# Moving the SBUF tensors behind yT by 96 bytes, in an attention and two-layer MLP kernel

## The edit

`mu` (64 bytes in each partition) is allocated right behind `yT` and no longer behind `wraw`, and a new tensor `even` of 32 bytes, which nothing uses, follows it. Every tensor from `u_hi` to `wraw` so starts 96 bytes later, and every tensor from `w_hi` on starts 32 bytes later. No instruction is added or removed. By the change's own description, the dense operands lie at 32 modulo 64 bytes before and at multiples of 256 bytes after.

```diff
@@ -104,6 +104,8 @@
             return ctx.enter_context(nc.semaphore(name))
 
         yT = sb("yT", [128, B, DC, ST])
+        mu = sb("mu", [128, 2, 2, DC])
+        even = sb("even", [128, 8])
         with ExitStack() as layers:
             u_hi, u_lo = sb("u_hi", [128, DC, 2 * CH], f32r, layers), sb("u_lo", [128, DC, 2 * CH], f32r, layers)
             h_hi, h_lo = sb("h_hi", [128, 8, CH], f32r, layers), sb("h_lo", [128, 8, CH], f32r, layers)
@@ -116,7 +118,6 @@
         as_sum = sb("as_sum", [128, 4, 512])
         kept = sb("kept", [128, 4, MOVE])
         wraw = sb("wraw", [128, 2, 1024])
-        mu = sb("mu", [128, 2, 2, DC])
 
         with ExitStack() as dense:
             w_hi = sb("w_hi", [128, 8, 512], f32r, dense)
```

## The computation

```python
def _attn_ref(q, k, v):            # B, H, S, D = 2, 8, 768, 64; block 32, window 16
    k_sum = k.reshape(B, H, nb, block, D).max(axis=3)
    v_sum = v.reshape(B, H, nb, block, D).mean(axis=3)
    scores_l = scale * np.matmul(q, k.transpose(0, 1, 3, 2))
    mask_l = np.abs(pos[:, None] - pos[None, :]) < window
    scores_s = scale * np.einsum('bhsd,bhnd->bhsn', q, k_sum) + np.log(block)
    a = softmax(concatenate([where(mask_l, scores_l, -1e9), scores_s]))
    return np.matmul(a, concatenate([v, v_sum]))

def _moe_ref(x, U, V, w_ch1, w_ch2):       # x: 2 x 768 x 512, w_ch1 512 x 2048
    u = x + (x.transpose(0, 2, 1) @ U @ V).transpose(0, 2, 1)
    return u + np.maximum(u @ w_ch1, 0.0) @ w_ch2

def _moe2_ref(x, mu_k, mu_r, w_k, w_v, w_r):   # w_k 512 x 1024, w_v 1024 x 512, w_r 512 x 512
    xk = mu_k * x + (1.0 - mu_k) * x_prev
    xr = mu_r * x + (1.0 - mu_r) * x_prev
    k = np.maximum(xk @ w_k, 0.0)
    return sigmoid(xr @ w_r) * (k * k @ w_v)
```

## Baseline

| | before |
|---|---|
| median of 3 executions | 506.25 us (505.79 to 507.12) |
| profiled execution, own time | 505.25 us |
| profiled execution, span | 503.4 us |
| DVE busy | 315.8 us (63%) |
| ACT busy | 236.8 us (47%) |
| POOL busy | 93.6 us (19%) |
| mean granted TensorE clock | 0.997 |
| HBM read, written | 36.84 MB, 3.15 MB |

### Its profile

How to read it: one execution, slowest core, us unless ns; L and a number is a source line. 1 busy time by engine, 2 the same in 40 slices (tenths; PEclk the granted TensorE clock), 3 DMA queues, 4 the chain that set the end, 5 groups by cost and what they waited for, 6 DMA issues and landing times.

```text
span 503.4 us, 9632 instructions
## 1 busy us (share of the span) xinstructions
PE 493.0 (98%) x3808; PEld 469.3 (93%) x3808; DVE 315.8 (63%) x691; ACT 236.8 (47%) x469; POOL 93.6 (19%) x117
## 2 busy tenths in 40 slices
PE   8999999999999999999999999999799999999997
PEld 6679999999999999999999999998799999999997
DVE  5776654655455255577867686787857575767653
ACT  6585531442343254263544625435827364736451
POOL 6693310301000001400000000003323140505050
PEclk9999999999999999999999999999899999999999
DMA  8999533112022021142312221320010101010101
GB/s 282 336 261 265 155 116 109 43 44 85 5 81 83 1 85 43 54 155 83 126 42 88 82 83 43 125 85 0 2 43 2 42 1 44 0 43 1 44 1 42
DMA packets 13133, 40.61 MB, mean 81 GB/s; under 512 B 1728, under 2 KB 2240, under 8 KB 13088
## 3 DMA queue, kind: packets, MB, share of 16 engines
q1 hardware_dynamic: 12656, 39.20, 24.6%
q10 hardware_dynamic: 432, 0.79, 0.4%
HBM read 36.84 MB, written 3.15 MB: 79 GB/s over the span
## 4 chain that ended last, share of the span: by engine, by line
PE 89%; DVE 4%; ACT 3%; DMA 2%; issue 1%; SPq 0%; DVEq 0%
PE ps L1200 66%; PE ps L1526 11%; PE ps L1444 9%; PE ps L1255 2%; DVE bt_sum L1090 1%; DMA wraw<-in_w 1%; PE ps L1203 1%; DMA vT<-in_vT 1%; ACT P L583 1%; DVE bt_lo L1117 1%; DVE scratch L1134 0%; ACT as_hi L701 0%; ACT bt_hi L696 0%; DVE P L845 0%; DVE vsum L835 0%
## 5 line engine op out<-in xcount | busy, mean ns | idle before, releaser
L1200 PE MATMUL ps<-h_hi,w_hi 128*128 128x384 f32 x256 | 87.2, 341 | 0.2 <-DVE yT L1049 0.2
L1200 PE MATMUL ps<-h_hi,w_lo 128*128 128x384 f32 x256 | 85.9, 335 | 0.0
L1200 PE MATMUL ps<-h_lo,w_hi 128*128 128x384 f32 x256 | 85.9, 335 | 0.0
L559 POOL TENSOR_TENSOR as_sum<-scratch 128x256 f32<-128x256 f32 x24 | 19.2, 799 | 240.8 <-DVE scratch L1134 240.8
L1200 PE MATMUL ps<-u_hi,w_hi 128*128 128x384 f32 x160 | 55.2, 345 | 0.0
L1200 PE MATMUL ps<-xk_hi,m2a_lo 128*128 128x256 f32 x192 | 54.3, 283 | 0.0
L1200 PE MATMUL ps<-xk_lo,m2a_hi 128*128 128x256 f32 x192 | 54.3, 283 | 0.0
L1200 PE MATMUL ps<-xk_hi,m2a_hi 128*128 128x256 f32 x192 | 54.3, 283 | 0.0
L1200 PE MATMUL ps<-u_hi,w_lo 128*128 128x384 f32 x160 | 53.7, 336 | 0.0
L1200 PE MATMUL ps<-u_lo,w_hi 128*128 128x384 f32 x160 | 53.7, 336 | 0.0
L1200 PEld LDWEIGHTS ps<-h_hi,w_hi 128*128 128x128 f32 x256 | 48.0, 188 | 2.0 <-issue 1.5
(11 more groups left out here) (178 smaller groups left out, 1179.1 us busy)
## 6 DMA issues: line engine op xcount, KB each, us to landing
wraw<-in_w SPq DMA_DIRECT2D x42, 512.0 KB, 3.6
vwin<-in_vw SPq DMA_DIRECT2D x7, 580.5 KB, 11.8
kT<-in_kT SPq DMA_DIRECT2D x8, 400.0 KB, 9.3
vT<-in_vT SPq DMA_DIRECT2D x8, 384.0 KB, 9.3
out<-scratch SPq DMA_DIRECT2D x11, 256.0 KB, 2.0
qt<-in_qT SPq DMA_DIRECT2D x6, 384.0 KB, 11.1
vwin<-in_vw SPq DMA_DIRECT2D x1, 387.0 KB, 8.8
qt<-in_qT ACTq DMA_DIRECT2D x1, 384.0 KB, 7.1
```

The source lines that it names most:

```text
L559: nc.gpsimd.tensor_tensor(summed_a(n), x, y, op).then_inc(a_step, 1)
L1200: return nc.tensor.matmul(o, lhsT, rhs, start=start, stop=stop)
```

## Timing with the edit

Run time stayed within half a per cent, up by 0.32%.

The changed kernel takes 507.81 us (506.70 to 508.88, 17 executions) where the kernel before takes 506.25 us (504.74 to 507.56, 17 executions): ratio 1.0032, with a 95% interval of 1.0020 to 1.0044. It is slower by about 1.6 us. The profiled executions' spans are 503.4 us before and 505.7 us after.

The account below looks back on a forecast made before the run. TensorE was taken to bound the kernel, busy for 98% of the span and 89% of the chain of waits. The sum was 506.25 - 0.2 (transfers) - 0.1 (other engines) = about 506.0 us, no change; range 503.4 to 507.8.

Parts of the forecast that it names:

- The step that failed is the first: First of three ways moved addresses could act, through TensorE's dense matmuls: moving read nothing to win, no sign of slower loads.
- other engines add next to nothing: Vector, scalar and GpSimd work: off the path but for TensorE waits of at most 2.5 us; under 0.1 us.
- the moving read has nothing to win: Dense matmuls, 256 to 384 columns: 283 to 335 ns, 0.41 ns a column, one per cycle at 2.4 GHz; no gain.
- the other 178 ns of a matmul: Rest of a 283 ns dense matmul beyond its columns: about as long as a weight load, 188 ns.
- all dense loads take 188 to 192 ns: Dense weight loads: given as the reason for seeing no sign that the start address slows them.
- that one nanosecond: Supposed saving per dense matmul if the start address slowed weight loads: 1 ns in some 2,850 is 2.9 us.
- the one group out of line: a_hi with w_lo, 48 matmuls at 299 ns: 16 x 48 = 0.8 us, at most half expected to go.
- transfers and the other engines give 0.3 us back: Transfers into SBUF in the first 60 us: perhaps 0.2 us back; vector, scalar and GpSimd work: under 0.1 us.
- operands at equal offsets colliding: Dense operands in SBUF: would cost 16 ns on some hundred matmuls, about 508 us; chance of slower 0.14.

## Looking back

### Why the prediction was wrong

The forecast was 506.0 us, no change; the measured ratio is 1.0032, 507.81 us for 506.25, 1.6 us more. The step that failed is the first: it put at nothing what the operands' addresses do to a matmul's spacing, the time from its start to the next one's.

The main cause: the move set every moving operand of the last stage at the same address modulo 256 as its weights (distance 0, where most pairs were 64 bytes apart before), and there a 256-column matmul starts every 120 ns in place of every 113 ns. It hits 216 matmuls of as with bt and 144 of a with w, all products with w_v, and 72 of a with bt by 2 ns. The steps of that stage grew from 26.7 to 27.1 us. In the profiled pair this is the whole difference of 2.3 us; the medians differ by 1.6 us, with an interval of 1.0 to 2.2. Moving mu alone, which brings the operands to that distance without one of them lying at a multiple of 64, made the kernel slower by the factor 1.0047 (1.0030 to 1.0065). Moving everything by 32 bytes, which rounds the addresses and keeps the distances, gave 1.0006 (0.9989 to 1.0022).

Step by step:

- That TensorE bounds the kernel and other engines add next to nothing, since TensorE is 89% of the chain of waits: right. No other engine's busy time moved by over 0.5 us.
- That the moving read has nothing to win, because 384 columns take 52 ns more than 256: this is the step that failed. The slope compares two lengths, and they react differently: 384-column matmuls stayed at 173 ns through the change. The 256-column group that the step used was xk with m2a, at distance 0 and so already at 120 ns. A slope could not show a loss that the change would bring to other groups. Against 173 ns for 384 columns the slope of starts is (173 - 120) / 128 = 0.41 ns. Against the groups at 113 ns it is 0.47. The same trace had bt with as at 276 to 278 ns beside xk with m2a at 283, same shape, same clock. That difference was nearly the whole effect, and it was passed over.
- That the other 178 ns of a matmul are about its weight load, and so a term of its time: wrong. Records of 276 ns start 113 ns apart, so some 163 ns of each overlap the next matmul. In matmuls alone at distance 0, 512 columns are spaced 226.7 ns and 256 columns 119.7, so 256 more columns take 107 ns; by that estimate 6 ns of a spacing of 113 and 13 ns of one of 120 are left beside the columns.
- That all dense loads take 188 to 192 ns and so show no sign of an address effect: the sign was in those 4 ns. With 256 columns and outside the stretch at the lower clock, loads are at 188 to 189 ns at distance 64 and 191 to 192 ns at 0, and those of as with bt went from 188 to 192 ns with the change. (The matmuls that one nanosecond was multiplied with number 2,724, not 2,850.)
- That the one group out of line, w_lo with a_hi at 299 ns, might shrink: misread. It is a mean over two clocks. In this stretch of the kernel before (count, then duration in ns as min, median and max; then the window with the granted clock, 0.67):

```profile
L1526 PE MATMUL ps<-w_lo,a_hi x6: 415/415/416, 356.1 to 357.6; 128*128 128x256 f32 x6
```

```profile
354.40:358.40 4.00, 3.96 (x23) 3.96 (x24) 3.94 (x5) 3.97 (x8) 2.81 (x3) 0.67 0.00 0
```

  In part of this window the granted clock was at 0.5, the 1.2 GHz level (0.67 on the mean of the 4 us), after TensorE had waited for a_lo. Elsewhere the group is at 276 ns. In the changed kernel such a low stretch, of 3.4 us in both, began 0.8 us earlier and fell more on w_hi with a_hi, the product before, which made it 304 ns.
- That transfers and the other engines give 0.3 us back: nothing of it was seen. TensorE is busy 0.8 us more in the first 20 us, and yet the last stage starts at 334.8 us in both profiled executions.
- The way named for a slower kernel, operands at equal offsets colliding, was the right mechanism with the wrong sizes and too small a chance, 0.14: it was priced from the row with the low clock, 16 ns on some hundred matmuls. It measured nearly 7 ns on 360 and 2 ns on 72, less about 1 ns won on each of 144 with 512 columns. That its 508 us is close to the measured 507.81 us is luck: the size is over twice too large and the count under a quarter.

What stays open is how the address enters. Matmuls alone, with no other engine at work, show the effect modulo 256 bytes of the distance between weights and moving operand; that the two reads hinder each other is a guess, and whether the weights of the next matmul or its own are meant could not be told, since all follow at multiples of 512 bytes. And distance 64, 113 ns in most of its groups in the kernel, was never below 117.6 ns in the matmuls alone; with every 256-column pair of the kernel at 64 the profiled execution had 118 ns too.

### What to carry to other kernels

Compare groups of one shape within a trace, by the spacing of their starts and not by their durations; if two differ without a wait or a lower clock, look at their addresses. For 256 columns it was the distance between moving operand and weights that counted, not the roundness of either: here 64 bytes more ahead of m2a, the weights of the last stage's first product, and nothing else, took the kernel to a ratio of 0.9951 (0.9927 to 0.9976), and with b, the moving operand of a later product, brought from distance 0 to 64 as well, to 0.9921 (0.9898 to 0.9945). Change one distance at a time and time it, since a round layout can be the worst one and the same distance can have two spacings.

### What the runs showed of the hardware

- With 256 fp32r columns and 128-column weights the spacing of starts at full clock lies between 113.3 and 120.1 ns, by the distance (start of the moving operand less start of the weights, modulo 256 bytes) and by what ran before. Over 24 matmuls the figure repeats within 0.1 ns when 256 is added (within 0.8 ns with 384 columns), and at distance 0 or 64 it stays within 0.4 ns when both move together. At 4, 8, 16 and 32 KB further distance 0 gives 119.7 to 120.1 ns. The section "Back-to-back issue gap" of the page "TensorE: Matmul & The Clock Gate" of the Trainium skill gives N / 2.4 + 2.5 ns for an isolated matmul, by estimate from it 109.2 ns for 256 columns, and about 131 ns for 512 columns in a stream of weight loads and matmuls. Neither agrees with these matmuls: no group here comes below 113 ns with 256 columns or below 226 ns with 512, and the measurement decides.
- In matmuls alone what is best depends on the length: 192 for 256 columns (113.7 ns), 32 and 64 for 384 (173.3 to 173.4 ns against up to 176.7), 0 for 512 (226.7 ns against up to 234.0).
- There is memory in it. At distance 192, stretches of the same 24 matmuls were spaced 113.3 ns behind 384 columns at 0 and 117.7 ns behind 512 columns at 0, and kept that in the next stretch.
- The section on the two separate sides of the page "SBUF — State Buffer" of the Trainium skill says that on the engine side only the port pair shared by VectorE and GpSimd causes contention. Here TensorE alone, with the other engines idle, has 113.3 to 120.1 ns by where its operands lie and what ran before; that page's rule does not cover this.
